# Weight sums of the joint run on VectorE, products ordered by their parts, and T1 and T2 summed whole behind attention, in a fused attention, MoE and projection kernel

### Which function is being tuned?

```
for b in range(nb):                       # blocked linear attention with decay, 8 heads of 64
    intra = einsum(einsum(qb, kb) * Dmask, vb)
    inter = einsum(qb * lam_pow, kv_state)
    out[:, :, sl] = intra + inter
    kv_state = lam_block * kv_state + einsum(kb * rev_pow, vb)
x = out as (1536, 512)
for e in range(4):                        # every expert on every token, F = 1024
    h = maximum(x @ w1[e], 0.0)
    y += p[:, e:e + 1] * (h @ w2[e])
h = (y @ w1) * (y @ w2) @ w3              # d_ff = 1024
out = h @ w_out
```

### What does the change do?

- **Start.** Four blank matmuls stand where five were. The first fold step takes its twelve matmuls by parts (`fold_start`): four high by high, which wait for the rounding only, then four low by high, then four high by low.
- **Attention.** `t12_part` is gone. T1 and T2 are summed whole (128x1024 each) after the last chunk. T3 and T4 come behind the first `gate` of run 0, the low part of T1 moves from POOL to DVE (`t1_low`), and the second and third gates and `sum_u2` come before the low part of T3. PE's first run is now P1, Ua, P2, Ub, P6, P5, P7, P4, P3.
- **Joint.** POOL makes the low part of run 17's weights first and its T2 before its T1. B22's low part, the four weight sums of run 17 and their low part move from POOL to DVE, between `sum_u2` and `sum_c21` of run 16. ACT rounds run 17's weights earlier and copies Ua out before it rounds T2.
- **End.** The last group is computed, added and stored in two halves of 256 columns.

Constants, and SP's last stores:

```
-    BLANKS = 5
+    BLANKS = 4
...
-    FIRST_PIECES = ("P1", "Ua", "P2", "P6", "Ub", "P7", "P5", "P4", "P3")
+    FIRST_PIECES = ("P1", "Ua", "P2", "Ub", "P6", "P5", "P7", "P4", "P3")
...
-                sp.dma_start(out[t * P:(t + 1) * P, :], outs[:, t, :]).then_inc(out_done, 16)
-            sp.wait_ge(out_done, 16 * NC * ST)
+                if i < NC * ST - 1:
+                    sp.dma_start(out[t * P:(t + 1) * P, :], outs[:, t, :]).then_inc(out_done, 16)
+                    continue
+                sp.dma_start(out[t * P:(t + 1) * P, 0:HW], outs[:, t, 0:HW]).then_inc(out_done, 16)
+                sp.wait_ge(acc_done, GR * (NQ + FG) + 1)
+                sp.dma_start(out[t * P:(t + 1) * P, HW:DM], outs[:, t, HW:DM]).then_inc(out_done, 16)
+            sp.wait_ge(out_done, 16 * (NC * ST + 1))
```

POOL, in attention and at the joint:

```
-                if i in (9, 10):
-                    pool.wait_ge(t_hi, 1)
-                    low(xs_l[:, T1, i - 9, :], t1[:, i - 9, :], xs_h[:, T1, i - 9, :]).then_inc(tp_lo, 1)
...
+            a_low(NQ + 1)
             for which, rows in ((B11, slice(0, KH)), (B21, slice(KH, KT))):
                 for k in range(KH):
                     pool.wait_ge(b_hi, NB + 1 + (which == B21))
                     low(xs_l[:, which, k, :], acc[:, rows.start + k, 0:CW], xs_h[:, which, k, :]).then_inc(b_lo, 1)
+            t_low(1, T2, T2_AT)
             t_low(1, T1, t1)
-            t_low(1, T2, T2_AT)
-            for k in range(KH):
-                pool.wait_ge(b_hi, NB + 3)
-                low(xs_l[:, B22, k, :], acc[:, KH + k, CW:2 * CW], xs_h[:, B22, k, :]).then_inc(b_lo, 1)
             t_low(1, T4, T4_AT)
             for w in range(NQ, RUNS):
-                if w + 1 < RUNS:
+                if NQ < w < RUNS - 1:
```

ACT, in attention, in run 0, and at the joint:

```
-                    if i in (8, 9):
-                        t_high(0, i - 8)
-            for k in (2, 3):
-                t_high(0, k)
...
                 snapshot(w)
+                if w == 0:
+                    for k in range(4):
+                        t_high(0, k)
...
+            a_high(NQ + 1)
             for d in range(KT):
                 xc_high(d)
             b_high(B11, slice(0, KH), slice(0, CW), grouped(NQ - 1, 0) - KH)
             b_high(B21, slice(KH, KT), slice(0, CW), grouped(NQ - 1, 0))
             t_high(1, 0)
-            a_high(NQ + 1)
-            t_high(1, 1)
-            b_high(B22, slice(KH, KT), slice(CW, 2 * CW), grouped(NQ - 1, 1))
...
                         factor(4, "Ua", bank_u)
+                        t_high(1, 1)
                         snapshot(w)
                         t_high(1, 2)
+                        b_high(B22, slice(KH, KT), slice(CW, 2 * CW), grouped(NQ - 1, 1))
+                        t_high(1, 3)
                         factor(5, "Ub", bank_u)
-                        t_high(1, 3)
```

DVE, in attention, in run 0, and in the first projection run:

```
-                if i == ST + 1:
-                    dve.wait_ge(route_out, 16)
-                if ST < i <= NB:
-                    t12_part(i - ST - 1)
             third_low(NCH - 1)
-            t3_sum(0)
-            t4_sum(0)
+            t1_sum(0)
+            t2_sum(0)
...
                     gate_piece(0, "Ua", bank_u)
+                    t3_sum(0)
+                    t4_sum(0)
+                    t1_low()
+                    gate_piece(1, "P2", bank_x)
+                    gate_piece(2, "Ub", bank_u)
+                    sum_u2(w)
                     t3_low(0)
-                    gate_piece(1, "P2", bank_x)
-                    sum_u2(w)
-                    gate_piece(2, "Ub", bank_u)
...
+            def b22_low():
+                dve.wait_ge(b_hi, NB + 3)
+                sub(xs_l[:, B22, :, :], x22, xs_h[:, B22, :, :]).then_inc(b_lo, KH)
...
                     sum_u2(w)
+                    if w == NQ:
+                        b22_low()
+                        weight_sums(w + 1)
                     add_groups(before, (4, 5, 6, 7))
                     sum_u3(w)
                     dve.wait_ge(h_lo, n)
                     sum_c22(w, a_tile[3])
+                    if w == NQ:
+                        weight_sums_low(w + 1)
```

PE, in the first fold step, in P6, in P5, and in the last group:

```
+            def fold_start():
+                pe.wait_ge(w3_hi, 1)
+                pe.wait_ge(wo_hi, 1)
+                for r in range(FG):
+                    mm(fold_bank(r), f3h[:, 0, r * P:(r + 1) * P], foh[:, 0, :], start=True, stop=False)
+                pe.wait_ge(w3_lo, 1)
+                for r in range(FG):
+                    mm(fold_bank(r), f3l[:, 0, r * P:(r + 1) * P], foh[:, 0, :], start=False, stop=False)
+                pe.wait_ge(wo_lo, 1)
+                for r in range(FG):
+                    last = mm(fold_bank(r), f3h[:, 0, r * P:(r + 1) * P], fol[:, 0, :], start=False, stop=False)
+                last.then_inc(w3_read, 1)
...
-                    pe.wait_ge(tp_lo, 4 if w == 0 else 10)
+                    pe.wait_ge(tp_lo, 2 if w == 0 else 6)
...
+                if w == 0:
+                    pe.wait_ge(t1_lo, 1)
+                if w == NQ:
+                    pe.wait_ge(tp_lo, 8)
...
-            groups(NQ + FG - 1, range(GR))
+            groups(NQ + FG - 1, range(GR - 1))
+            Q = NQ + FG - 1
+            c, s = BLOCKS[-1], Q % 2
+            for half in range(2):
+                g = GR * (Q + 1) - 1 + half
+                pe.wait_ge(acc_done, g - GB + 1)
+                cols, ts = slice(half * HW, (half + 1) * HW), slice((ST - 1) * P, ST * P)
+                for u in range(2):
+                    for i, (x, y) in enumerate(split3((hh[:, 2 * c + u, ts], hl[:, 2 * c + u, ts]),
+                                                      (d_h[s][:, u, cols], d_l[s][:, u, cols]))):
+                        last = mm(group_bank(g)[:, 0:HW], x, y, start=u == 0 and i == 0, stop=u == 1 and i == 2)
+                last.then_inc(group_done, 1)
```

More of the change, by code:

```diff
@@ L34, in attention_moe_projection @@
     CW = 512
+    HW = DM // 2
     NC = T // CW
@@ L296, in summed @@
         def summed(phase, which):
-            k = (T1, T2, T3, T4).index(which) + 1
-            return 2 * ST + 2 + k if phase else 2 * ST - 2 + k
+            return 4 * phase + (T1, T2, T3, T4).index(which) + 1
         def tokens(i):
@@ L832, in _, with weight_sums @@
                 w3_low(1, c)
-            for j in range(2):
+            def weight_sums(j):
                 r = up_src(j)
-                dve.wait_ge(wa_hi, j + 1)
-                sub(w_l[j][:, A11:A22 + 1, :], r, w_h[j][:, A11:A22 + 1, :]).then_inc(wa_lo, 1)
                 dve.wait_ge(wa_lo, j + 1)
@@ L846, in _, with weight_sums_low @@
                 tt(r[:, A12, :], r[:, A12, :], r[:, A22, :], ALU.subtract).then_inc(ws_sum, 1)
+            def weight_sums_low(j):
                 dve.wait_ge(ws_hi, j + 1)
-                sub(w_l[j][:, S3:S2 + 1, :], r, w_h[j][:, S3:S2 + 1, :]).then_inc(ws_lo, 1)
+                sub(w_l[j % 2][:, S3:S2 + 1, :], up_src(j), w_h[j % 2][:, S3:S2 + 1, :]).then_inc(ws_lo, 1)
+            for j in range(2):
+                dve.wait_ge(wa_hi, j + 1)
+                sub(w_l[j][:, A11:A22 + 1, :], up_src(j), w_h[j][:, A11:A22 + 1, :]).then_inc(wa_lo, 1)
+                weight_sums(j)
+                weight_sums_low(j)
             def mask(i):
@@ L888, in _, with t1_sum, t1_low, t2_sum @@
             x12, x22 = acc[:, 0:KH, CW:2 * CW], acc[:, KH:KT, CW:2 * CW]
[L890 to L906 removed]
+            def t1_sum(phase):
+                if phase == 0:
+                    dve.wait_ge(route_out, 16)
+                    dve.wait_ge(att_left, NB)
+                else:
+                    dve.wait_ge(acc_done, grouped(NQ - 1, 1) - KH)
+                tt(t1[:, :, :], x12, x11, ALU.subtract).then_inc(t_sum, 1)
+            def t1_low():
+                dve.wait_ge(t_hi, 1)
+                sub(xs_l[:, T1, :, :], t1[:, :, :], xs_h[:, T1, :, :]).then_inc(t1_lo, 1)
+            def t2_sum(phase):
+                if phase:
+                    dve.wait_ge(acc_done, grouped(NQ - 1, 1))
+                dve.wait_ge(b_lo, NB + KH if phase else ST)
+                dve.wait_ge(t_sum, summed(phase, T1))
                 tt(x11, x22, t1[:, :, :], ALU.subtract).then_inc(t_sum, 1)
@@ L1064, in _ @@
             add_groups(NQ - 1, (8, 9))
-            t1_sum()
+            t1_sum(1)
             add_groups(NQ - 1, (10, 11))
-            t2_sum()
+            t2_sum(1)
             t3_sum(1)
@@ L1125, in _ @@
                     hidden_low(n + 5)
-            add_groups(NQ + FG - 1, range(GR))
+            add_groups(NQ + FG - 1, range(GR - 1))
+            g = GR * (NQ + FG) - 1
+            for half in range(2):
+                dve.wait_ge(group_done, g + half + 1)
+                cols = outs[:, ST * BLOCKS[-1] + ST - 1, half * HW:(half + 1) * HW]
+                tt(cols, group_bank(g + half)[:, 0:HW], cols, ALU.add).then_inc(acc_done, 1)
         @block.tensor
@@ L1356, in _ @@
             p2(0)
+            ub(0)
             p6(0)
-            ub(0)
+            p5(0)
             p7(0)
-            p5(0)
             p4(0)
```

24 lines of the change are left out of this document (7 added, 17 removed).

### Where does the old version spend its time?

One profiled execution on the slowest core, in us unless ns is written; L12 is line 12 of the kernel. 1 busy time (PEld: TensorE's weight loads), 2 busy tenths in 40 slices (PEclk: granted clock), 3 DMA queues, 4 the chain that ended last, 5 costly groups with the idle time before them and its releaser, 6 DMA issues.

```text
span 796.8 us, 9980 instructions
## 1 busy us (share of the span) xinstructions
PE 779.2 (98%) x3850; PEld 643.9 (81%) x3850; DVE 435.1 (55%) x623; ACT 208.0 (26%) x292; POOL 448.0 (56%) x396
## 2 busy tenths in 40 slices
PE   9999899999999999999999999999998799999998
PEld 7888778888888888888888888888886688888886
DVE  7549964554554545455545545455487353736355
ACT  7422241222222212212222222122134331223110
POOL 8837676566547556565665575565649633342400
PEclk9999999999999999999999999999999899999999
DMA  9986121010210110210100111101100100100004
GB/s 340 324 286 217 32 101 53 1 54 26 67 53 14 41 54 1 92 53 1 53 28 27 53 57 37 53 1 53 53 0 1 66 16 25 53 28 0 1 1 158
DMA packets 26446, 51.29 MB, mean 64 GB/s; under 512 B 3096, under 2 KB 8736, under 8 KB 26400
## 3 DMA queue, kind: packets, MB, share of 16 engines
q1 hardware_dynamic: 26240, 50.64, 18.7%
q10 hardware_dynamic: 160, 0.02, 0.0%
HBM read 45.38 MB, written 5.28 MB: 64 GB/s over the span
## 4 chain that ended last, share of the span: by engine, by line
PE 92%; DVE 4%; POOL 3%; ACT 1%; issue 0%; DVEq 0%
PE banks L1258 40%; PE banks L1231 27%; PE banks L1241 15%; PE banks L1144 5%; POOL xs_l L517 2%; PE banks L1156 1%; DVE probs L855 1%; PE banks L1188 1%; PE banks L1180 1%; DVE qs L865 1%; POOL w_l L517 1%; PE banks L1204 1%; DVE xc_l L803 0%; DVE t L894 0%; PE banks L1196 0%
## 5 line engine op out<-in xcount | busy, mean ns | idle before, releaser
L517 POOL TENSOR_TENSOR hl<-ring,hh 128x512 fp32r<-128x512 f32 x96 | 137.9, 1450 | 163.6 <-ACT hh L625 163.6
L997 DVE TENSOR_TENSOR acc<-banks,acc 128x512 f32<-128x512 f32 x216 | 147.8, 690 | 148.9 <-PE banks L1258 136.4
L625 ACT ACTIVATE hh<-ring 128x512 fp32r<-128x512 f32 x120 | 75.9, 632 | 408.7 <-DVE ring L974 345.9
L517 POOL TENSOR_TENSOR w_l<-up_raw,w_h 128x1024 fp32r<-128x1024 f32 x44 | 105.8, 2404 | 90.2 <-ACT w_h L625 90.2
L1258 PE MATMUL banks<-hh,d_h 128*128 128x512 f32 x384 | 149.4, 389 | 0.0
L1258 PE MATMUL banks<-hl,d_h 128*128 128x512 f32 x384 | 149.4, 389 | 0.0
L1258 PE MATMUL banks<-hh,d_l 128*128 128x512 f32 x384 | 149.4, 389 | 0.0
L1231 PE MATMUL banks<-xs_h,w_h 128*128 128x512 f32 x336 | 131.7, 392 | 5.9 <-POOL w_l L517 4.7
L1231 PE MATMUL banks<-xs_h,w_l 128*128 128x512 f32 x336 | 131.2, 391 | 0.0
L1231 PE MATMUL banks<-xs_l,w_h 128*128 128x512 f32 x336 | 131.2, 390 | 0.0
L1258 PEld LDWEIGHTS banks<-hh,d_l 128*128 128x128 f32 x384 | 72.1, 188 | 15.0
(11 more groups left out here) (122 smaller groups left out, 992.0 us busy)
## 6 DMA issues: line engine op xcount, KB each, us to landing
dn_raw<-in_moe_w SPq DMA_DIRECT2D x16, 512.0 KB, 3.2
up_raw<-in_moe_w SPq DMA_DIRECT2D x14, 512.0 KB, 3.3
w_raw<-in_w3T SPq DMA_DIRECT2D x16, 256.0 KB, 6.4
up_raw<-in_w SPq DMA_DIRECT2D x8, 512.0 KB, 3.3
pb<-route_scratch SPq DMA_DIRECT2D x12, 256.0 KB, 3.4
out<-acc SPq DMA_DIRECT2D x12, 256.0 KB, 2.0
wo_raw<-in_w_out SPq DMA_DIRECT2D x8, 256.0 KB, 5.2
chunk_w<-in_kT SPq DMA_DIRECT2D x8, 256.0 KB, 4.2
```

What stands on the lines that cost most here:

```text
L517: return tt(dst, whole, high.bitcast(F32), ALU.subtract)
L625: return nc.scalar.activation(dst, src, ACT.Copy)
L997: tt(cols, group_bank(g), cols, ALU.add).then_inc(acc_done, 1)
```

### How long did it take before?

| | us |
|---|---|
| median of 3 runs | 799.42 (798.56 to 799.57) |
| the profiled execution | 798.63 |
| its span in the trace | 796.8 |
| PE busy | 779.2 (98%) |
| DVE busy | 435.1 (55%) |
| POOL busy | 448.0 (56%) |
| ACT busy | 208.0 (26%) |

### Did it help?

About level: a run takes 0.21% less time than it did.

The changed kernel takes 797.7 us (median of 18 runs, 794.91 to 799.33), the kernel before 799.2 beside it (18 runs, 798.36 to 799.95). The ratio is 0.9979, 95% interval 0.997 to 0.9987: 1.5 us faster, where 2.9 had been forecast. The forecast of 796.5 is 1.2 us too low; its range, 792.6 to 800.0, holds the result.

What follows compares the result with a forecast made beforehand. PE, on 92% of the chain, was taken as the bound, through its waits and slow clock. Start, attention and run 0 (+0.66), joint (-3.25) and end (-0.3) gave -2.9: 799.42 to 796.5 us, range 792.6 to 800.0.

Steps and rivals of the forecast that it cites:

- Start: Kernel start: first real matmul from 5.63 to 5.03, second step not waiting; -0.55 us, between 0 and -0.8.
- Attention: Attention chunks without the T1 and T2 parts: P1 of run 0 comes earlier, -3.95 us, bounds -0.84 to -4.1.
- Run 0: P1 to first group: PE waits for DVE and POOL, 21.67 us instead of 16.51; +5.16.
- rival D: Run 0: the clock falls once in the waits, 2.05 us on top; 798.6 us, chance 0.22.
- E: Run 0: clock stays low until the groups, partly hidden behind POOL; +1.5 in all, 800.9 us, chance 0.12.
- Joint: Runs 16 and 17: P4 waits 3.45 us behind the weight sums; -5.3 plus 2.05 for the clock, -3.25.
- End: Last addition and last store halved: -0.3 us, between -0.6 and +0.1.
- B: Joint: the clock holds in the wait; -4.95 in all, 794.5 us, chance 0.17.
- C: Joint: weight sums slip past POOL, P4 starts at 613.0; -7.7 there, 792.1 us, chance 0.11.
- F: Attention gives only 0.84 us; +0.2 in all, 799.6 us, chance 0.05.

Runs made afterwards that it cites:

- run 17: Not a follow-up run: a stretch of PE matmuls inside the kernel, at the joint ahead of the projection; with run 16, 132 matmuls needing 29.9 us.
- run 16: Not a follow-up run: a stretch of PE matmuls inside the kernel, at the joint after the experts' groups; with run 17, 132 matmuls needing 29.9 us.
- start_only: The kernel before with only the new start (four blank matmuls, first fold step by parts): 798.74 us, ratio 0.9992.
- att_warm: The kernel before with only the new attention and run 0, plus blank matmuls ahead of P7's and P4's waits in run 0: 800.1 us, ratio 1.0009.
- joint_warm: joint_only with 12 blank matmuls ahead of the wait of P4 of run 16: 794.98 us, ratio 0.9948.
- joint_u3_first: joint_only with `sum_u3` of run 16 moved ahead of the four weight sums of run 17: 793.35 us, ratio 0.9928.
- joint_only: The kernel before with only the new joint: 796.89 us, ratio 0.9965.
- att_d_early: att_reorder with POOL's low part of the first down weights between T2's and T4's, and ACT rounding them ahead of T3 and T4: 800.4 us, ratio 1.0018.
- att_reorder: The kernel before with only new attention and run 0, DVE making T3's low part and `sum_u2` first, PE taking P7 before P5: 801.91 us, ratio 1.0032.
- all_better: The changed kernel with the moves of joint_u3_first and att_reorder: 796.37 us, ratio 0.996.

### Why was the prediction right and where it was wrong?

- **Start: wrong in size, by 1.3 us in the profiled pair.** The first real matmul went forward as forecast (5.63 to 4.93). Two steps failed. The forecast has "one of the twelve" at half clock; here the first four started 0.40 us apart, and the twelve took 3.43 us instead of 2.94. And the second step's low part "is ready at 6.83 + 0.69": that time hangs on the landing of a transfer, which came 1.8 us later in this run (ACT waits 2.27 us for it), so that PE waited another 0.8. The first slip is the one that comes back in the other new starts, the second in only one more. Over all profiled starts the two variants are level within 0.1 us, and start_only's median is 0.35 under before: the forecast's upper bound, 0, was the better value.
- **Attention: right.** -3.85 against -3.95, with the waits that were forecast: P1 "near 92" is 93.36, 0.78 of it the start's.
- **Run 0: the mechanism right, the size short by 1.1 us.** P5, P7 and P4 wait 0.60, 2.03 and 0.78 where 1.0, 2.3 and 0.9 stood. That POOL decides the first group is shown by att_warm, 21.23 us against the 21.67 of the forecast. What failed is the chance given to rival D: the clock did fall, in a wait of 2.03 us after one of 0.60. As E said, part of it hid behind POOL: of the 2.7 us by which P3 was late, 1.5 arrive at the first group. With it the attention part is a loss of 3.3 us, not of 1.2 (5.16 - 3.95). The 1.2 is near what it costs when the clock holds, 0.7 to 1.2. (E's 4.1 us for 18 matmuls is worked out with 0.227 each; at half clock they start 0.43 apart, so 0.20 each, 3.6.)
- **Joint: right, by errors that cancel.** P4 of run 16 waits 3.09 us, forecast 3.45, behind the four weight sums, two of which take 1.51 and 1.37. The alternation of DVE and POOL at SBUF is what the runs show again and again: 3.38 us beside a POOL instruction for what takes 1.21 alone. (The Trainium skill, "SBUF — State Buffer", "Who interferes with whom", has it that such instructions exclude each other; the traces agree, 1.51 and 1.37 us beside POOL against 0.42 alone.) The clock cost 1.3 us, not 2.05: from P4 of run 16 to P4 of run 17 it is 18.12 us here and 16.79 in joint_warm. Against that stands a wait that the forecast did not have at all, 1.53 us ahead of P4 of run 17, because I followed DVE's queue through run 16 and let run 17 pass as "60 matmuls" without following the queue there.
- **End: right.** -0.47. The last half store (L457) landed in 1.7 us, where the whole one took 2.0, and so it did in all five kernels that have it:

```profile
DMA to landing us min/median/max: 1.7/1.7/1.7
```

From the first projection group to the issue of the last store it is 155.76 us instead of 155.96, so 0.2 comes from the shorter addition and 0.3 from the landing. The forecast gave the landing 0.1, and the -0.5 by the Trainium skill, "DMA: Bandwidth & Descriptors", "Anatomy of one DMA", was the better value for the end. That section's fit is for transfers that GpSimd issues, though, and this store goes through SP's queue. The other half store (L455), of the same size, took 2.0 us, so the size alone does not explain it; why the two differ stays open.
- **The rivals.** B, at 794.5, is what the three runs with clock 1.000 show (794.9 to 795.2). C did not happen: the weight sums wait for POOL. With them out of the way, in joint_u3_first, P4 starts where C had it: 613.81, less the 0.9 by which that trace is late from the start on, against 613.0. D happened and cost less than it was given, E did not, F is excluded by attention's -3.85.

The clock was the uncertain thing in two places, and it was treated as one yes or no for each. The 18 runs show both answers from one and the same program. That the median came within 1.2 us of the forecast is in part luck: in the profiled pair three steps fell short by 1.3, 1.1 and 0.4 us and only 0.1 of the 2.9 was left; the medians, which mix both answers of the clock, stand between this and the runs at full clock (-4.2).

### What carries over to other kernels?

When work is moved to a less busy engine, ask what is queued behind it there and who waits for that. One call moved (the sum that PE needs ahead of four sums that it needs later) was worth 3.5 us, more than the whole change. Work that is taken out of one stage's shadow is only cheaper if the next stage has a shadow too: here DVE and POOL took turns on it, and every order that was tried only moved the wait. A wait of 2.0 us, shortly behind one of 0.6, was enough here to bring PE to half clock in most runs, so price that with the wait, and test it with blank matmuls: they tell how much of a loss is clock and how much is waiting. When the runs of one program fall into two groups by their mean clock, compare like with like: the parts added up in those runs and not in the medians.

### What did the runs show of the hardware?

- **The price of a wait in clock differs for equal waits.** 3.13 us ahead of P4 in joint_only brought 13 matmuls at 0.50, 3.09 us in the changed kernel brought 6. In both the clock is back near 620.6, though PE resumed work at 614.9 in one and at 617.8 in the other. Waits of 1.42, 1.53 and 1.79 us left it full, and so did one of 3.27 us in att_d_early, behind which the granted clock is 1.00 from 105 to 117; one of 2.03 us, after 0.60 a few microseconds sooner, brought it down. These are single traces: six of the ten runs of att_d_early had a mean clock of 0.991 to 0.994 against 0.998 in the profiled one, so it fell there more often than the trace shows. I can give no rule for it.
- **The clock can hold while PE idles over 4 us.** In att_reorder it held through a wait of 3.32 us (ended 114.84) and fell only at 116.3, when PE was at work again; in all_better, at the same place and in the same order, a wait of 3.37 us brought it down before it ended. In att_d_early it is 1.00 through the wait of 4.76 us ahead of P6 of run 17 (ended 623.74) and falls between 624 and 625.
- **DVE and POOL alternate by whole instructions.** In att_d_early T3's low part began on DVE at 102.72, POOL's `d_l` ended at 105.01, and the low part ended at 106.10: 2.29 us of waiting and 1.09 of work, where it takes 1.21 alone. POOL's own 3.34 us began at 101.67, with DVE at work until 102.79: 1.12 of waiting and 2.22 of work, where it takes 2.40 alone. In the changed kernel the low part of T3 took 1.94 beside POOL.
- **Of two stores of half the size one landed in 2.0 us and the last in 1.7**, in all five kernels that have them; whole ones took 2.0 to 2.3.
